# Another sequence for converting the first group's operands and the first unit's weights during attention

**Profile.** How to read it: one execution, slowest core, us unless ns; L and a number is a source line. 1 busy time by engine, 2 the same in 40 slices (tenths; PEclk the granted TensorE clock), 3 DMA queues, 4 the chain that set the end, 5 groups by cost and what they waited for, 6 DMA issues and landing times.

```text
span 595.1 us, 9230 instructions
## 1 busy us (share of the span) xinstructions
PE 578.9 (97%) x3566; PEld 555.4 (93%) x3566; DVE 360.2 (61%) x472; ACT 307.6 (52%) x533; POOL 173.3 (29%) x187
## 2 busy tenths in 40 slices
PE   7986899999999999999999999999999999999997
PEld 6875899999999999999999999998888999999886
DVE  3587555557634675867345778668773666667332
ACT  1444566764423776745326655565444555555321
POOL 2557244200031545000132454420050554530000
PEclk9998899999999999999999999999999999999999
DMA  8891122341220222322211322224121522223202
GB/s 310 287 332 53 36 72 72 80 133 36 72 70 6 84 78 55 100 78 64 72 37 37 82 70 62 71 77 121 53 71 43 171 70 72 72 72 106 72 0 106
DMA packets 24219, 52.83 MB, mean 89 GB/s; under 512 B 1776, under 2 KB 1904, under 8 KB 24176
## 3 DMA queue, kind: packets, MB, share of 16 engines
q1 hardware_dynamic: 24176, 52.25, 28.8%
HBM read 49.09 MB, written 3.15 MB: 88 GB/s over the span
## 4 chain that ended last, share of the span: by engine, by line
PE 94%; DVE 2%; issue 1%; ACT 1%; DMA 1%; POOL 0%; SPq 0%; DVEq 0%; POOLq 0%
PE bank L461 39%; PE bank L411 16%; PE bank L413 16%; PE bank L414 16%; PE bank L385 2%; PE bank L379 1%; PE bank L354 1%; DMA arena<-attn_in 1%; PE bank L364 1%; DVE arena L799 1%; ACT arena L624 1%; PE bank L502 0%; DVE x_lo L699 0%; DVE arena L817 0%; ACT x_hi L553 0%
## 5 line engine op out<-in xcount | busy, mean ns | idle before, releaser
L411 PE MATMUL bank<-x_hi,w_hi 128*128 128x384 f32 x560 | 187.2, 334 | 0.0
L414 PE MATMUL bank<-x_hi,w_lo 128*128 128x384 f32 x560 | 187.1, 334 | 0.0
L413 PE MATMUL bank<-x_lo,w_hi 128*128 128x384 f32 x560 | 187.1, 334 | 0.0
L690 DVE TENSOR_TENSOR w_lo<-raw,w_hi 128x512 fp32r<-128x512 f32 (+2 forms) x148 | 147.3, 1012 | 53.5 <-ACT w_hi L534 53.3
L944 POOL TENSOR_TENSOR raw<-raw 128x256 f32<-128x256 f32 x40 | 31.1, 776 | 324.0 <-DMA raw<-w 324.0
L534 ACT ACTIVATE w_hi<-raw 128x512 fp32r<-128x512 f32 (+2 forms) x148 | 108.9, 763 | 17.9 <-PE bank L414 10.2
L411 PEld LDWEIGHTS bank<-x_hi,w_hi 128*128 128x128 f32 x560 | 105.1, 188 | 0.1
L413 PEld LDWEIGHTS bank<-x_lo,w_hi 128*128 128x128 f32 x560 | 105.1, 188 | 0.1
L414 PEld LDWEIGHTS bank<-x_hi,w_lo 128*128 128x128 f32 x560 | 105.1, 188 | 0.0
L564 ACT ACTIVATE g_hi<-arena 128x768 fp32r<-128x768 f32 x56 | 47.5, 848 | 103.6 <-PE bank L461 103.6
L725 DVE TENSOR_TENSOR g_lo<-arena,g_hi 128x768 fp32r<-128x768 f32 x56 | 55.5, 991 | 74.6 <-ACT g_hi L564 74.6
(11 more groups left out here) (70 smaller groups left out, 601.5 us busy)
## 6 DMA issues: line engine op xcount, KB each, us to landing
raw<-w SPq DMA_DIRECT2D x68, 512.0 KB, 3.7
arena<-attn_in SPq DMA_DIRECT2D x24, 512.0 KB, 6.1
out<-x SPq DMA_DIRECT2D x1, 1536.0 KB, 8.0
out<-x SPq DMA_DIRECT2D x6, 256.0 KB, 2.0
arena<-tables SPq DMA_DIRECT2D x1, 518.0 KB, 5.3
arena<-tables SPq DMA_DIRECT2D x1, 256.0 KB, 8.6
ident<-ident_in SPq DMA_DIRECT2D x1, 64.0 KB, 10.6
gain<-gain_in SPq DMA_DIRECT2D x1, 2.0 KB, 10.8
```

The source lines that it names most:

```text
L411: pe.matmul(dst, w_hi[q][:, w], x_hi[:, x], start=start and kk == 0, stop=False, skip_group_check=True)
L413: pe.matmul(dst, w_hi[q][:, w], x_lo[:, x], start=False, stop=False, skip_group_check=True)
L414: mm = pe.matmul(dst, w_lo[q][:, w], x_hi[:, x], start=False, stop=kk == 1, skip_group_check=True)
L690: dve.tensor_tensor(w_lo[q % 3][:, dst], src, w_hi[q % 3][:, dst].bitcast(F32), ALU.subtract)\
```

**Old kernel.**

| | before |
|---|---|
| median of 3 executions | 599.92 us (599.78 to 600.32) |
| the profiled execution's own time | 596.87 us |
| its span in the trace | 595.1 us |
| mean granted clock of TensorE | 0.991 |
| busy share: TensorE, VectorE, ScalarE, GpSimd | 97%, 61%, 52%, 29% |
| share of TensorE in the chain that ended last | 94% |

**Task.**

```python
for t in range(S):
    state = gamma * state + einsum('bhd,bhe->bhde', k[:, :, t], v[:, :, t])
    y[:, :, t] = scale * einsum('bhd,bhde->bhe', q[:, :, t], state)
x = y as (1536 tokens, 512)
h = x @ w_in;  x = (h * sigmoid(1.702 * h)) @ w_out            # 512 -> 2048 -> 512
xn = x / sqrt(mean(x * x) + 1e-6) * rms_g
g = xn @ w_gate;  out = (g * sigmoid(g) * (xn @ w_val)) @ w_out   # 512 -> 1536 -> 512
```

**Modification.** The first unit's weights are loaded after step 4's operands instead of step 7's. GpSimd makes their four sums one in each of the turns 4 to 7 instead of all behind the last step. ScalarE converts in the sequence B11, B21, first piece of weights, T3, T1, second piece, T2, third piece, B22, T4, over the turns 3 to 9 and behind the last. VectorE takes each remainder in a turn behind the one of the split; those of T3 and of the third piece come in turn 11, that of T4 at the start of the first hidden unit. The number of instructions of each kind and their sizes stay as they were.

```diff
+UPPER = {True: (B11, B21, T3, T1, T2, B22, T4), False: (B11, B21, T1, T2, B22, T3, T4)}
...
 # SyncE
-                if a in (7, 9):
-                    load_weights((a - 7) // 2)
+                if a in (4, 9):
+                    load_weights(0 if a == 4 else 1)
...
 # ScalarE
-                for c in {3: (B11,), 4: (B21,), 7: (T1,), 8: (T2, B22), 9: (T3,), 10: (T4,)}.get(a, ()):
-                    split_x(0, c)
-                if a == 10:
+                if a == 3:
+                    split_x(0, B11)
+                elif a == 4:
+                    split_x(0, B21)
+                elif a == 5:
                     split_w(0, 0)
-            split_w(0, 1)
-            split_w(0, 2)
+                elif a == 6:
+                    split_x(0, T3)
+                elif a == 7:
+                    split_x(0, T1)
+                    split_w(0, 1)
+                elif a == 8:
+                    split_x(0, T2)
+                    split_w(0, 2)
+                elif a == 9:
+                    split_x(0, B22)
+            split_x(0, T4)
...
 # VectorE
-                dve.wait_ge(x_hi_done, 7 * i + c + 1)
+                dve.wait_ge(x_hi_done, 7 * i + UPPER[i == 0].index(c) + 1)
...
                 elif a == 7:
+                    lower_w(0, 0)
                     sum_x(0, T2)
+                elif a == 8:
                     lower_x(0, T1)
-                elif a == 8:
+                elif a == 9:
+                    lower_w(0, 1)
                     lower_x(0, T2)
+                elif a == 10:
                     lower_x(0, B22)
-                elif a == 9:
+                    sum_x(0, T4)
+                elif a == 11:
                     lower_x(0, T3)
-                    sum_x(0, T4)
-                elif a == 10:
-                    lower_x(0, T4)
-                    lower_w(0, 0)
+                    lower_w(0, 2)
...
-                    lower_w(r, 1)
+                    if n > 0:
+                        lower_w(r, 1)
+                    else:
+                        lower_x(0, T4)
...
-                    lower_w(r, 2)
+                    if n > 0:
+                        lower_w(r, 2)
...
 # GpSimd (weight_sum(r, k) is the k-th of the four sums that weight_sums(r) made)
+                if 4 <= a < 8:
+                    weight_sum(0, a - 4)
...
-                    weight_sums(r)
+                    for k in range(4):
+                        if r > 0:
+                            weight_sum(r, k)
```

More of the change, by code:

```diff
@@ L939, in decay_q, with weight_sum @@
                     .then_inc(q_decayed, 1)
-            def weight_sums(r):
+            def weight_sum(r, k):
                 s1, a11, a12, a21, a22, s2, s4 = (raw[r % 2][:, cols(k, 256)] for k in range(7))
[L943 to L950, removed]
+                if k == 0:
+                    pool.wait_ge(raw_in[r % 2], 16 * (r // 2) + 16)
+                    pool.tensor_tensor(s1, a21, a22, ALU.add).then_inc(w_sums, 1)
+                elif k == 1:
+                    pool.wait_ge(w_sums, sums_at[r] + 1)
+                    pool.tensor_tensor(s2, s1, a11, ALU.subtract).then_inc(w_sums, 1)
+                elif k == 2:
+                    pool.wait_ge(w_sums, sums_at[r] + 2)
+                    pool.tensor_tensor(s4, a12, s2, ALU.subtract).then_inc(w_sums, 1)
+                else:
+                    pool.wait_ge(w_sums, sums_at[r] + 1)
+                    pool.tensor_tensor(a21, a11, a21, ALU.subtract).then_inc(w_sums, 1)
             pool.wait_ge(table_in[0], 16)
```

**After the run.** Run time went down by 1.4%.

The changed kernel took 590.59 us (median of 4, 589.5 to 591.67), the kernel before 599.85 us beside it (599.25 to 600.32): ratio 0.9857, 95% interval 0.9833 to 0.9882. It is faster by 9.3 us, between 7.1 and 10.0 us by the interval.

The account below looks back on a forecast made before the run. TensorE and arriving data pace attention until its last two steps, then VectorE; TensorE is dense afterwards. Idle time 6.4 us plus half clock about 3 us, at most 9.4, less 2, gives about 7.5 us gain: 592.4 us, between 590.2 and 596.0.

Parts of the forecast that it names:

- The idle time of TensorE: Late attention: TensorE idles 3.74 us before one block of cross products and 2.63 us before the next; 6.4 us to win.
- The half clock: Late attention: granted clock 0.50 makes a block of cross products take 2.05 us instead of 1.16; about 3 us to win.
- The forecast's sum: Attention: 6.4 us of TensorE idle time plus about 3 us of half clock, 9.4 us at most, before 2 us left.
- The 2 us left for what stays in the way: End of attention: 2 us deducted for step 10's late keys, VectorE's remaining masks, states and conversions, and second unit's nearer sums.
- the keys of step 10: Attention, step 10: its keys arrive only at 45.38 us whatever the sequence; part of the 2 us deducted.
- The strongest way to the other side: Steps 5 to 7: earlier weights delay operands, TensorE pauses, clock falls, 2 to 3 us per step; about 603 us; slower 0.05.
- The forecast's argument against this way: Attention, step 8: state products already wait 1.51 us for data, so a delay of that size ahead of it is absorbed.

**Why the prediction was right.**

Forecast were 592.4 us and a gain of about 7.5 us; measured were 590.59 us, a gain of 9.3 us (7.1 to 10.0), inside the forecast range of 590.2 to 596.0 and near its lower end.

**The main cause is VectorE's order of work in the last steps of attention.** With VectorE's remainders put into their later turns, and ScalarE, GpSimd and the loads left as they were, the kernel took 590.09 us beside 598.96 us, a ratio of 0.9848, where the whole change has 0.9857. With only the other half of the change (weights loaded and split early, GpSimd's sums spread over the turns, operands of x in the old sequence) it took 597.64 us, a ratio of 0.9977.

**The account.** In the traces the first product starts 7.48 us earlier. The stretch that decides is VectorE's, from its mask of step 8 to the end of its last state. There VectorE no longer waits for splits that ScalarE has only just begun, which is 4.6 us. It has 6.3 us of conversions ahead of the last state instead of 9.0, which is 2.7 us. TensorE's last blocks, from that state to the first product, take 2.2 instead of 3.7 us at the upper clock, which is 1.5 us. That is 8.8 us, and the stretch started 1.4 us later in the profiled execution of the changed kernel: 7.4 us. A kernel in which only the waits went, with the same conversions ahead of the last state, took 593.47 us, ratio 0.9918. So the waits and the work ahead of the last state both count.

Of the 2.7 us, about 1.2 us are work that moved. That is an estimate: there were six conversions of 128x768 in the stretch, there are four and one of 128x512 now, and with GpSimd idle the rows show 0.95 and 0.68 us for them. The other 1.5 us are time that GpSimd, running beside VectorE, no longer adds. So the weights' half has a share in how the changed kernel gets there, though VectorE's order alone reaches the same time: with that alone, four conversions took 6.4 us.

**The idle time of TensorE, forecast as 6.4 us to be won.** Right in kind: of 3.74 and 2.63 us, 1.37 us are left, so 5.0 us were won. VectorE, busy without a pause, ends this last wait.

**The half clock, forecast as about 3 us, 0.9 for each block of cross products and somewhat less for each block behind.** As an account of TensorE's busy time this holds: from its cross products to the end of its outputs step 10 takes 2.2 us for 3.95. The last step takes 2.1 us for 3.55, so 3.2 us in all were won. As a cause on the chain, only the last step's 1.5 us count by the traces. With matmuls that nothing reads keeping the clock up through step 10, its block fell to 1.13 us, and the next one started 6.59 us behind it, where before it was 6.58. What TensorE saves there it would spend waiting for VectorE. The forecast's sum hides this, since a slower block shortens the wait behind it by the same amount. The time of that kernel, 597.22 us beside 598.96, a gain of 1.7 us (0.4 to 3.2), allows 1.5 as well as 3 us, so what the clock alone costs is not settled.

**The 2 us left for what stays in the way.** About right for the profiled execution: 1.37 us of idle time are left, and step 9 ended 0.8 us later (its output copied from 50.60 for 49.77 us). In TensorE's account the sum comes out: 5.0 and 3.2 us won, 0.8 us lost, 7.4 us. That it meets the forecast 7.5 us so closely is in part luck, because a slow start that the change did not make goes into it. The first step of this execution ended 1.2 us later at a clock of 0.50, which had fallen before the moved load was issued at 16.74 us, and steps 1 to 6 ended 1.65 us later. The load of step 10's operands, which waits for the end of step 6, was issued as much later, so the keys of step 10, forecast for 45.38 us whatever the sequence, were there only at 46.62 us. With VectorE's order alone, and no slow start, they were there at 44.98 us, and the copy of step 9's output began at 48.97 us.

**The strongest way to the other side, that the earlier load of weights holds back steps 5 to 7.** It did not come. In the changed kernel steps 2 to 6 ended no later than step 1 had, 1.65 us behind the kernel before, and step 7 only 0.07 us behind. The load acts the other way. With the weights' half alone, the outputs of step 7 were copied from 39.23 us, for 41.21 before, and the wait of 2.00 us for the keys of step 8 in front of their decay was gone: the weights had stood in the queue ahead of those keys. TensorE lost that lead again in step 9: it stood idle for 2.02 us behind VectorE's state of step 8, the blocks behind ran at the lower clock (2.08 us), and the output was copied from 51.03 us, for 49.77 before. That kernel took 597.64 us beside 598.96. The forecast's argument against this way, that step 8's state products already waited 1.51 us for data, holds by way of GpSimd: the row names no releaser, but the decay of those keys, which had waited 2.00 us for them, ended 0.1 us before the products began.

**What stays open.** The medians differ by 9.3 us, the two profiled spans by 7.5; the 1.8 us between them have no account. The profiled execution of the kernel before (596.87 us) was quicker than any of its four timed ones. Its 20 executions beside the experiments had spans of 594.5 to 599.3 us and mean clocks of 0.994 down to 0.986, the longest at the lowest clock. That slower executions lose more to the clock in attention, and that the new order spares them this, is argued and not shown by a trace of such an execution.

**What to carry to other kernels.**

On an engine that works in program order, place an instruction that needs another engine's result one turn behind the turn in which that result is made. Otherwise the engine can idle in front of work that was ready, as VectorE did here for 4.6 us. In the last turns before a stage ends, write only what the end needs, and put other conversions behind it if their reader comes later. Before adding a slow stretch of an engine to a sum, see on the chain of waits whether anything waits for its end.

**What the runs showed of the hardware.**

GpSimd beside VectorE lengthens some of VectorE's instructions and not others. A remainder of 128x768, which reads two tensors from SBUF, takes 0.95 us with GpSimd idle, and 2.07 us when it starts just behind a GpSimd instruction of 1.28 us in the changed kernel:

```profile
42.54 1.28 POOL L957 TENSOR_TENSOR arena<-arena 128x512 f32<-128x512 f32 x1
42.55 2.07 DVE L703 TENSOR_TENSOR w_lo<-raw,w_hi 128x768 fp32r<-128x768 f32 x1
...
56.76 0.95 DVE L712 TENSOR_TENSOR x_lo<-t,x_hi 128x768 fp32r<-128x768 f32 x1
```

Where the remainder starts first, it keeps its time and GpSimd pays: two such GpSimd instructions then take 3.34 us instead of twice 1.28.

```profile
47.61 0.96 DVE L712 TENSOR_TENSOR x_lo<-x,x_hi 128x768 fp32r<-128x768 f32 x1
47.62 3.34 POOL L957 TENSOR_TENSOR arena<-arena 128x512 f32<-128x512 f32 x2
```

A pair of masks, of which one input lies in PSUM, takes 1.29 us in every row of these traces, with GpSimd busy or idle. The Trainium skill, GPSIMD Engine Reference, section 1 (Specifications), says that GpSimd's interfaces to SBUF are shared with VectorE, and that the VectorE instructions in contention are those in a 2-port performance mode or with two inputs in SBUF. For the second kind the traces agree, with 2.07 us for 0.95; the masks are not of that kind, and no run here tests the first kind.

TensorE's granted clock fell to its lower level (1.2 GHz, 0.50 in the rows) behind an idle stretch of 3.74 us in the kernel before, of 3.05 us in the kernel where only the waits went, and of 2.02 us in the one with the weights' half alone. The blocks of cross products behind them took 2.04 to 2.08 us. Behind the 1.37 us that the changed kernel has left at the end of attention the clock stayed at the upper level (2.4 GHz), and the block took 1.13 us. The length of the last idle stretch does not tell it alone. At the start of the changed kernel the products behind an idle stretch of 2.27 us still took 0.69 us, as at the upper level, and those behind one of 1.10 us took 1.12 us:

```profile
9.17 0.69 PE L366 MATMUL bank<-arena 128*64 128x64 f32 x16 [2.27 <-POOL arena L949]
...
12.44 1.12 PE L366 MATMUL bank<-arena 128*64 128x64 f32 x16 [1.10 <-POOL arena L949]
```
